# Transposing a 768 x 768 weight on TensorE between products instead of on VectorE in 32 x 32 blocks

**Profiler page.** The page is one execution under the profiler, slowest core; times in us unless marked ns, Lnnn a source line. Parts: engine busy times, 40 slices in busy tenths (PEclk is TensorE's granted clock), DMA queues, the critical chain, the costliest instruction groups (busy, mean ns, idle before and its releaser), DMA issues.

```text
span 281.3 us, 5870 instructions
## 1 busy us (share of the span) xinstructions
PE 272.6 (97%) x1977; PEld 252.1 (90%) x1977; DVE 224.8 (80%) x609; ACT 168.8 (60%) x467; POOL 93.0 (33%) x112
## 2 busy tenths in 40 slices
PE   6889999998999999999999999999999999999996
PEld 5778888887889999998899889998899999999996
DVE  5699999997789999974630975997759899898942
ACT  3789998997977648742234336615464454554632
POOL 5635686476995976832000000000035000000000
PEclk9999999999999999999999999999999999999999
DMA  6999999999912401731810000000040000001414
GB/s 151 234 228 208 203 224 190 215 264 243 232 40 59 120 29 29 120 59 18 136 16 0 1 3 0 0 2 0 0 149 2 0 0 2 1 1 58 167 59 168
DMA packets 70235, 25.55 MB, mean 91 GB/s; under 512 B 63146, under 2 KB 66750, under 8 KB 70206
## 3 DMA queue, kind: packets, MB, share of 16 engines
q1 hardware_dynamic: 69390, 24.99, 41.0%
q10 hardware_dynamic: 816, 0.20, 0.3%
HBM read 22.03 MB, written 3.15 MB: 89 GB/s over the span
## 4 chain that ended last, share of the span: by engine, by line
PE 83%; DVE 5%; DMA 3%; ACT 3%; issue 2%; SPq 1%; POOL 0%; ACTq 0%; DVEq 0%; POOLq 0%
PE psum L910 70%; PE psum L823 4%; PE psum L851 3%; DMA q_nat<-in_q_dram 2%; DVE neg_s L1355 2%; ACT probs L1082 2%; PE psum L834 2%; PE psum L791 2%; PE psum L865 1%; DMA k_nat<-in_k_dram 1%; DVE k_win L1382 1%; PE psum L876 1%; DVE qT L1393 1%; ACT qT L1066 1%; SPq L544 0%
## 5 line engine op out<-in xcount | busy, mean ns | idle before, releaser
L1082 ACT ACTIVATE probs<-neg_s,neg_max 128x120 f32<-128x120 f32 x96 | 36.8, 387 | 2.1 <-DVE neg_max L1355 1.9
L726 POOL TENSOR_TENSOR vn_lo<-vn_all,vn_hi 128x768 fp32r<-128x768 f32 x3 | 5.8, 1963 | 80.1 <-ACT vn_hi L1202 80.1
L823 PE MATMUL psum<-k_win,qT 128*128 128x120 f32 x192 | 30.7, 285 | 1.0 <-POOL k_win L678 0.6
L1355 DVE CUSTOM_DVE_ANT_0 neg_s<-psum,mask 128x120 f32<-128x120 f32 x96 | 24.4, 276 | 5.0 <-PE psum L823 4.7
L823 PEld LDWEIGHTS psum<-k_win,qT 128*128 128x128 f32 x192 | 24.9, 191 | 2.8 <-issue 0.8
L1425 DVE SCALAR_TENSOR_TENSOR psum<-xT,conv_c,psum 128x384 f32<-128x384 f32 x48 | 25.9, 616 | 0.2 <-ACT psum L1120 0.2
L726 POOL TENSOR_TENSOR g_lo<-work,g_hi 128x384 fp32r<-128x384 f32 x16 | 16.0, 1015 | 10.4 <-ACT g_hi L1180 10.4
L1082 ACT ACTIVATION_READ_ACCUMULATOR probs<-neg_s,neg_max 128x1 f32 x96 | 18.3, 191 | 0.0
L851 PEld LDWEIGHTS psum<-probsT,v_win 120*64 120x64 f32 x384 | 13.2, 137 | 4.5 <-issue 4.5
L851 PE MATMUL psum<-probsT,v_win 120*64 120x64 f32 x384 | 16.4, 228 | 0.2 <-ACT probsT L1096 0.2
L1375 DVE TENSOR_TENSOR probs<-probs,psum 128x480 f32<-128x480 f32 x24 | 15.7, 653 | 0.8
(11 more groups left out here) (181 smaller groups left out, 803.9 us busy)
## 6 DMA issues: line engine op xcount, KB each, us to landing
v_win<-in_v_dram SPq DMA_DIRECT2D x16, 240.0 KB, 5.5
v_nat<-in_v_dram SPq DMA_DIRECT2D x8, 384.0 KB, 4.3
k_nat<-in_k_dram SPq DMA_DIRECT2D x14, 192.0 KB, 4.4
q_nat<-in_q_dram SPq DMA_DIRECT2D x14, 192.0 KB, 4.8
raw<-in_moe_w_spatial_dram SPq DMA_DIRECT2D x24, 96.0 KB, 3.3
raw<-in_moe_w_in_dram SPq DMA_DIRECT2D x8, 256.0 KB, 3.1
out_dram<-rows SPq DMA_DIRECT2D x12, 128.0 KB, 1.8
out_dram<-rows SPq DMA_DIRECT2D x6, 256.0 KB, 2.0
```

The lines of the kernel that those rows point to most:

```text
L726: nc.gpsimd.tensor_tensor(dst_lo, src, dst_hi.bitcast(F32), ALU.subtract).then_inc(lo_sem, 1)
L823: ins = nc.tensor.matmul(bank_s(i)[:, g, :], qT[:, s, 2 * t + g, :], k_win[:, s, 2 * t + g, :], start=True, stop=True)
L1082: ins = nc.scalar.activation(probs[:, i % RING, g, :], neg_s[:, i % 3, g, :], ACT.Exp, bias=neg_max[:, i % 4, g:g + 1], scale=-1.0, accum_ ...
L1355: nc.vector.tensor_tensor_reduce(out=neg_s[:, i % 3, g, :], in0=bank_s(i)[:, g, :], in1=mask[:, e, :], scale=-(float(D) ** -0.5), scalar=B ...
```

**Starting point.**

| what | value |
|---|---|
| time, median of 3 runs | 283.11 us (283.07 to 283.37) |
| time of the profiled execution | 283.07 us |
| span of the profile | 281.3 us |
| PE (TensorE matmul) busy | 272.6 us, 97% |
| DVE (VectorE) busy | 224.8 us, 80% |
| ACT (ScalarE) busy | 168.8 us, 60% |
| POOL (GpSimd) busy | 93.0 us, 33% |
| granted TensorE clock | 1.0 in the whole span |
| chain that ended last | PE 83%, DVE 5%, DMA 3%, ACT 3% |

**Task.**

```python
# attention: B=2, H=8, S=768, D=64 -> x of 2 x 768 x 512
x = attn_out.transpose(0, 2, 1, 3).reshape(B, S, H * D)
# second layer, x of 2 x 768 x 512, conv over 5 positions
gate = 1.0 / (1.0 + np.exp(-gate_pre))
x = gate * (x @ w_val) @ w_out
# third layer, w_in 512 x 1024
h = np.maximum(x @ w_in, 0.0)
u, v = h[..., :512], h[..., 512:]
v_n = (v - mean(v)) / np.sqrt(var(v) + 1e-06)
v_s = np.einsum('ts,bsd->btd', w_spatial, v_n) + b_spatial[None, :, None]
out = (u * v_s) @ w_out2
```

**Modification.**

`w_spatial` is loaded as plain rows of 128 x 768, one DMA to a piece. TensorE transposes each piece in two groups of three 128 x 128 transposes, each group into one bank of the rotation; the twelve groups stand in pairs ahead of u groups 0, 1, 2, 4, 5 and 6. ScalarE copies each bank to `wsp_all` (128 x 384), and makes the high parts right behind the copies of groups 5 and 11 instead of behind u groups 1 and 6. VectorE's transposes are gone, and a `raw` buffer is free once TensorE has read it.

```diff
-        pieces += [None] * T
+        pieces += rows(w_spatial, T)
...
             for n in range(2 * b * C, 2 * (b + 1) * C):
+                if n in TURNED_AT:
+                    groups += [("turned", 2 * TURNED_AT.index(n)), ("turned", 2 * TURNED_AT.index(n) + 1)]
                 groups += [("u", n)]
...
                     if o >= W_SP:
-                        sp.wait_ge(wsp_taken, o - W_SP + 1)
+                        sp.wait_ge(wsp_turned, 2 * (o - W_SP + 1))
...
-                if n >= W_SP:
-                    src = w_spatial.rearrange("(c j) s -> j c s", j=BLOCK_T)
-                    for q in range(P // BLOCK_T):
-                        first = (n - W_SP) * P + q * BLOCK_T
-                        into = raw[q * BLOCK_T:(q + 1) * BLOCK_T, n % 3, :].rearrange("j (c i) -> j c i", i=BLOCK_T)
-                        sp.dma_start(into, src[:, :, first:first + BLOCK_T]).then_inc(w_loaded[n % 3], 16)
-                    return
...
+            def turned(n):
+
+                r, half = divmod(n, 2)
+                if half == 0:
+                    wait_piece(pe, W_SP + r)
+                wait_bank("turned", n)
+                for j in range(T // 2):
+                    s = half * (T // 2) + j
+                    ins = nc.tensor.transpose(bank("turned", n, DM)[:, j * P:(j + 1) * P],
+                                              raw[:, (W_SP + r) % 3, s * P:(s + 1) * P], ident[:, :])
+                ins.then_inc(wsp_turned, 1)
...
+            def take_wsp(n):
+
+                act.wait_ge(wsp_turned, n + 1)
+                r, half = divmod(n, 2)
+                j, r = divmod(r, T // 2)
+                nc.scalar.activation(wsp_all[:, at(half, j), :, r * P:(r + 1) * P],
+                                     bank("turned", n, T // 2 * P).rearrange("p (s t) -> p s t", t=P),
+                                     ACT.Copy).then_inc(wsp_taken, 1)
...
-                act.wait_ge(wsp_taken, T // 2 if n == 0 else T)
+                act.wait_ge(wsp_taken, 6 if n < 2 else 12)
...
+                if kind == "turned":
+                    take_wsp(n)
+                    if n == 5:
+                        high_wsp(0)
+                        high_wsp(1)
+                    if n == 11:
+                        high_wsp(2)
...
-            def turn_wsp(m):
-
-                wait_piece(dve, W_SP + m)
-                half, s = divmod(m, T // 2)
-                for j in range(2):
-                    ins = nc.vector.transpose(wsp_all[:, at(half, j), s, :],
-                                              raw[:, (W_SP + m) % 3, j * HALF:(j + 1) * HALF])
-                ins.then_inc(wsp_taken, 1)
...
-HIGH_WSP_AT = {1: (0,), 6: (1, 2)}
+TURNED_AT = (0, 1, 2, 4, 5, 6)
```

More of the change, by code:

```diff
@@ L254, in attention_gated_mlp @@
         vn_sum_split = sem("vn_sum_split")
+        wsp_turned = sem("wsp_turned")
         wsp_taken = sem("wsp_taken")
@@ L348, in attention_gated_mlp @@
         W_SP = len(pieces)
-        pieces += [None] * T
+        pieces += rows(w_spatial, T)
         def wait_piece(eng, n):
-            eng.wait_ge(w_loaded[n % 3], 16 * sum(1 if m < W_SP else P // BLOCK_T for m in range(n % 3, n + 1, 3)))
+            eng.wait_ge(w_loaded[n % 3], 16 * (n // 3 + 1))
         def n_split(n):
@@ L385, in wait_bank @@
                 before, m = groups[g - len(BANKS)]
-                taken = {"val": val_used, "fused": fused_split, "u": u_ready,
+                taken = {"val": val_used, "fused": fused_split, "u": u_ready, "turned": wsp_taken,
                          "v": v_relu}[before]
@@ L400, in wait_group @@
         def wait_group(eng, kind, n):
-            eng.wait_ge(group_done, place[kind, n] + 1)
+            eng.wait_ge(group_done, sum(k != "turned" for k, _ in groups[:place[kind, n] + 1]))
         between = [("win", 0), ("win", 1), ("gate", 0)]
@@ L568, in load_piece @@
             def load_piece(n):
+                src, width = pieces[n]
                 o = n - 3
@@ L571, in load_piece @@
                     if o >= W_SP:
-                        sp.wait_ge(wsp_taken, o - W_SP + 1)
+                        sp.wait_ge(wsp_turned, 2 * (o - W_SP + 1))
                     else:
                         sp.wait_ge(w_split, n_split(o))
-                if n >= W_SP:
-                    src = w_spatial.rearrange("(c j) s -> j c s", j=BLOCK_T)
-                    for q in range(P // BLOCK_T):
-                        first = (n - W_SP) * P + q * BLOCK_T
-                        into = raw[q * BLOCK_T:(q + 1) * BLOCK_T, n % 3, :].rearrange("j (c i) -> j c i", i=BLOCK_T)
-                        sp.dma_start(into, src[:, :, first:first + BLOCK_T]).then_inc(w_loaded[n % 3], 16)
-                    return
-                src, width = pieces[n]
                 sp.dma_start(raw[:, n % 3, 0:width], src).then_inc(w_loaded[n % 3], 16)
@@ L624, in _ @@
                         (P, S))).then_inc(b_loaded, 16)
-            sp.wait_ge(group_done, len(groups))
+            sp.wait_ge(group_done, sum(kind != "turned" for kind, _ in groups))
             sp.dma_start(wout2_all[:, :, :], w_out2.rearrange("(c p) n -> p c n", p=P)).then_inc(wout2_loaded, 16)
@@ L977, in _ @@
                     turn_q(p + 1, PIECES - 1)
-            for kind, n in groups[VALS_IN:place["u", 0]]:
+            for kind, n in groups[VALS_IN:place["turned", 0]]:
                 if kind == "val":
@@ L983, in _ @@
                     fused(n)
-            for kind, n in groups[place["u", 0]:]:
+            def turned(n):
[8 more added lines that the diff above has]
+                ins.then_inc(wsp_turned, 1)
+            for kind, n in groups[place["turned", 0]:]:
+                if kind == "turned":
+                    turned(n)
                 if kind == "u":
@@ L1238, in _ @@
                     nc.scalar.activation(u[:, c, w], bank("u", n, HALF), ACT.Relu).then_inc(u_ready, 1)
-                    for m in HIGH_WSP_AT.get(n, ()):
-                        high_wsp(m)
                     for m in HIGH_VN_AT.get(n, ()):
@@ L1510, in _ @@
                                                    op1=ALU.subtract).then_inc(fused_split, 1)
[L1511 to L1514, removed]
             for n, ij in enumerate(BASE_B):
@@ L1743 @@
 V_DMAS = 4
-BLOCK_T = 32
 V_SLOTS = 3
```

**Effect.** Slower: a run takes 1.6% more time than it did.

| what | before | after |
|---|---|---|
| time, median of 5 runs | 283.37 us (283.07 to 283.68) | 288.16 us (287.52 to 289.66) |
| time of the profiled execution | 283.07 us | 287.47 us |
| span of the profile | 281.3 us | 285.8 us |
| PE busy | 272.6 us | 276.9 us |
| DVE busy | 224.8 us | 219.4 us |

The changed kernel takes 1.0157 times the time of the kernel before, with a 95% interval of 1.0117 to 1.0198, that is 3.3 to 5.6 us more. VectorE does 5.4 us less, TensorE 4.3 us more and ScalarE 6.3 us more.

The account below looks back on a forecast made before the run. The prediction took TensorE's unbroken stream from 119.87 to 278.77 us as the bound. It summed 283.1 + 4.0 (36 transposes at 0.110 us) + 0.1 (bubbles) = 287.2 us, range 286.4 to 288.6.

Parts of the forecast that it names:

- the length of TensorE's stream: From 119.87 us to 278.77 us only TensorE's unbroken matmul stream counts; the 36 added transposes lie squarely on the path.
- 0.110 us for a transpose: Pitch from the attention stage, 0.44 us for four raw_out transposes; 36 between the first u products make 3.96 us.
- the sum: Added TensorE time among the first u products: 36 x 0.110 = 3.96 us of transposes, plus 0.1 us for bubbles.
- bubbles at the twelve switches between products and transposes: Small gaps in TensorE's stream among the first u products, at twelve changes of operation; 0.1 us added.
- the relief of VectorE: Twelve stream transposes of 536 ns (6.4 us) leave VectorE, idle 9.4 us before this tile's splits; removal off the path.
- ScalarE's new copies: Bank-emptying 128x384 copies of about 0.49 us; ScalarE had 8.5 us idle before the u evictions, so new waits rare.

**Why the prediction was right.**

- The main cause is the length of TensorE's stream. Before the change, from 120 us to the end the chain that ended last was an unbroken run of TensorE matmuls, and the change put 36 transposes of 128 x 128 f32 into it. The stretch from the first u product's slot to the first v product grew from 16.85 to 20.80 us, +3.95 us. With 36 such transposes alone added to the kernel before it took 20.81 us.
- The size was right. The prediction took 0.110 us for a transpose from the distance of starts in the attention stage and came to 3.96 us. The record of one transpose lasts 272 ns, and with that the sum would have been 9.8 us. In the changed kernel it is 0.66 us for six, and with 12 instead of 36 transposes in place 1.26 us in all, so 0.105 to 0.110 us each.
- The prediction added 0.1 us for bubbles at the twelve switches between products and transposes. That was not needed: the stretch grew by 3.95 us where the sum had 4.06. The first four products behind the transposes took 0.79 us instead of 0.70, but the transposes themselves stood only 0.095 us apart (0.57 us for six), and both together make 0.110 us each. With two transposes to a pair of groups instead of six, a pair cost 0.21 us, in proportion.
- That the relief of VectorE is worth nothing was right. VectorE was 5.4 us less busy in all, where the prediction counted 6.4 us of transposes. VectorE idled 9.4 us ahead of its next work on this weight (the low parts) before and 14.5 us after, and with its transposes done twice (6.3 us more) the kernel took 1.0000 times the time of before (0.9965 to 1.0036), with TensorE's chain from 100 us on still in one piece. The Trainium skill, page "VectorE: DVE Perf Modes", section "Rules for kernel authors", says to transpose 128 x 128 on TensorE if a PSUM destination is acceptable. Here the measurement decides otherwise: TensorE had no time left from 100 us on and VectorE had, and the kernel with that form was slower by 4.79 us.
- That ScalarE's new copies (492 ns, twelve of them) would bring no waits was right: TensorE waited for nothing in either kernel from 100 us on, and from the first v product to the end of its chain both took 124.28 us.
- The forecast was 287.2 us and the measurement 288.16 us. The middle was low by about 1 us, of which 0.26 us is that the kernel before took 283.37 instead of 283.11 us in the wider set of runs. The rest, about 0.7 us, lies in no term of the sum, and is less than the comparison resolves: its interval, 3.3 to 5.6 us more, holds the sum's 4.06 us. Of the 4.4 us in the first pair of profiled executions, 0.46 us had arisen before the u products, where the kernel starts them at 138.10 instead of 137.64 us. In the attention stage TensorE waits for loads: 1.3 us for raw_out in that profile, none for it when the same kernel was profiled again, with 2.3 us for q_nat instead. The difference is there by 86 us, where TensorE's chain becomes unbroken: that piece starts at 86.05 us before and at 86.51 us after. TensorE's code up to the first u products and the transposes ahead of them is the same in all these kernels, yet the kernel with VectorE's doubled transposes reached its u products at 138.19 us, the one with twelve transposes reached that point at 137.00 us, and the changed kernel, profiled again, at 138.44 us.
- So the whole time scatters more than the effect of a few transposes. By the medians the same changed kernel was 4.79 us slower in one comparison and 4.29 in another, and the transposes alone cost 3.47 us; each interval holds 3.95 us, so no cause need be sought for these differences. The kernel before itself ranged from 282.26 to 285.93 us in 19 runs. Part of that goes with the clock: its two longest runs (285.93 and 285.44 us) had a mean granted clock of 0.994, the other 17 had 0.999 or 1.0 and took 284.57 us at most. What stays open is whether a program's form shifts the attention stage by some tenths of a microsecond for good: with twelve transposes in place of 36 the time was +0.57 us (interval up to +1.05) where the stretch had grown by 1.26. The load form, 128 x 768 rows instead of blocks of 32 columns, was not tried alone. It cut the DMAs of this weight from 24 to 6 and the packets of that queue from 69390 to 51438; the stretch of the u products was as long with either form (20.80 and 20.81 us).

**What to carry to other kernels.**

Where the chain that ended last is one engine without a gap, anything moved to that engine costs its full pitch (what one more instruction adds to the stream), and anything moved away from an engine that waits gives nothing, as long as nobody waits for that engine. Take the pitch from the starts of a run of the same instruction in the same trace, with the first instructions behind it, and not from the duration of one record. To test such a sum, put the added instructions alone into the kernel before and compare the length of the one stretch in the traces, which here agreed to 0.01 us while whole times scattered by more than 1 us.

**What the runs showed of the hardware.**

- A 128 x 128 f32 transpose on TensorE costs 0.105 to 0.110 us in a dense stream at a granted clock of 1.0, though its record lasts 272 ns. Part of the cost shows up behind the transposes: the first four 128 x 384 products take 0.79 us instead of 0.70, after two transposes as after six. The starts of the transposes alone therefore tell too little, 0.57 us for six and 0.13 us for two, where the stretch grew by 0.66 and 0.21 us for each such run of transposes.
- The attention stage, the same code up to the first u product, let TensorE reach that point anywhere from 137.00 to 138.44 us in six profiled executions; the scatter of 1.44 us is as large as the effect of thirteen transposes. The waits for loads in that stage differ between those executions, but that they make up the whole scatter was not measured.
- Whole runs at a mean granted clock of 0.993 or 0.994 were the longest of their kernel in each set that had one: 285.93 and 285.44 us where the other 17 runs of the kernel before took 282.26 to 284.57, and 285.23 and 285.22 us where the other eight with VectorE's transposes doubled took 282.32 to 284.12.
- Into PSUM, VectorE's 128 x 384 stream transpose took 568 ns on average, against 557 ns into SBUF in the same kernel and 550 ns in the kernel before, which has the latter alone.
